# Turning h of the expert slots with ScalarE and VectorE moves and a VectorE block transposition, in place of TensorE

## The edit

In slots 1 to 29 TensorE no longer turns h. The rectification is done by 16 moves instead of one: each reads 32 partitions of `ps_s[0]` and every fourth block of 32 columns (256 in all), and writes them to another quarter of the partitions of `h_sb`, in contiguous columns. ScalarE makes the eight with a = 0, 1, VectorE the eight with a = 2, 3. One VectorE transposition of 32 x 32 blocks, from `h_sb` to `ps_s[1]`, then completes the turn. Slots 0 and 30 keep TensorE's transpositions. The orders of the slot bodies of ScalarE, VectorE and TensorE change with it.

```diff
--- before.py
+++ after.py
@@ -40,7 +40,12 @@
 GROUPS = ((0, T), (T, T + 2), (T + 2, T + 4), (T + 4, NT))
 W_OUT_AT = (6, 10, 12, 13)
 LAG = 3
+ACT_MOVES = [(a, g) for a in (0, 1) for g in range(Q)]
+DVE_MOVES = [(a, g) for a in (2, 3) for g in range(Q)]
 LATE = 2
+
+
+
 SURE = (SLOTS - LATE) * P
 LOADED = GROUPS[0][1] - 1
 
@@ -282,6 +287,7 @@
     xT_ready = sem("xT_ready")
     h_ready = sem("h_ready")
     relu_done = sem("relu_done")
+    relu_rest = sem("relu_rest")
     h_turned = sem("h_turned")
     hT_hi = sem("hT_hi")
     hT_ready = sem("hT_ready")
@@ -444,6 +450,15 @@
     def y_bank(i):
         return ps_s[0][:, 0:512] if last_slot(i) else ps_o[:, :]
 
+    def turned_by_pe(i):
+        return isinstance(i, int) and i in (0, SLOTS - 1)
+
+    def move_of(a, g):
+
+        rows, to = slice(a * (P // Q), (a + 1) * (P // Q)), slice(g * (P // Q), (g + 1) * (P // Q))
+        src = ps_s[0][rows, :].rearrange("p (c g j) -> p g c j", g=Q, j=P // Q)[:, g]
+        return h_sb[to, a * (FF // Q):(a + 1) * (FF // Q)].rearrange("p (c j) -> p c j", j=P // Q), src
+
     def quad_load(eng, par, row, g):
 
         quad = slice(g * (P // Q), (g + 1) * (P // Q))
@@ -928,11 +943,21 @@
 
             def hT_hi_out(i):
                 act.wait_ge(h_turned, i + 1)
+                if not turned_by_pe(i):
+                    act.wait_ge(slot_done, i + 1)
                 act.activation(hT_of(i)[:, 0, :], ps_s[1][:], ACT.Copy).then_inc(hT_hi, 1)
 
             def relu(i):
                 act.wait_ge(h_ready, i + 2)
-                act.activation(h_sb[:], ps_s[0][:], ACT.Relu).then_inc(relu_done, 1)
+                if has(i, 1):
+                    act.wait_ge(h_turned, i)
+                if turned_by_pe(i):
+                    last = act.activation(h_sb[:], ps_s[0][:], ACT.Relu)
+                else:
+                    for a, g in ACT_MOVES:
+                        to, src = move_of(a, g)
+                        last = act.activation(to, src, ACT.Relu)
+                last.then_inc(relu_done, 1)
 
             def store_y(i, par):
                 act.wait_ge(y_ready, i + 1)
@@ -955,20 +980,23 @@
             load_xg(3, 1, slot_rows(3))
 
             def act_slot(i, half, par, y, nxt):
-                hT_hi_out(i - 1)
-                if y:
-                    store_y(i - 2, par)
-                if not isinstance(i, int) or 1 < i + 1 < SLOTS:
-                    xT_hi_out(i + 1, 1 - par)
+                if isinstance(i, int) and i == 1:
+                    hT_hi_out(0)
                 relu(i)
                 if isinstance(i, int) and i == 2:
                     act.wait_ge(late_turned, 1)
                     act.activation(late_T[:].rearrange("p j s t -> p (j s t)"), late_bank, ACT.Copy).then_inc(late_ready, 1)
                 if not isinstance(i, int) or i + 3 < SLOTS:
                     load_xg(i + 3, 1 - par, slot_rows(i + 3))
+                if isinstance(i, int) and i == 1:
+                    xT_hi_out(2, 0)
+                hT_hi_out(i)
+                if not isinstance(i, int) or i + 2 < SLOTS:
+                    xT_hi_out(i + 2, par)
+                if not last_slot(i):
+                    store_y(i - 1, 1 - par)
 
             slots(act, act_slot)
-            hT_hi_out(SLOTS - 1)
 
             act.wait_ge(sure_ready, 1)
             act.wait_ge(one_eps_set, 1)
@@ -1237,6 +1265,8 @@
                 pe.wait_ge(split_done, e * CHUNKS + (CHUNKS if first else CHUNKS // 2))
                 if not isinstance(i, int) or i > 0:
                     pe.wait_ge(relu_done, i)
+                if has(i, 2):
+                    pe.wait_ge(relu_rest, i - 1)
                 for these in (((0, 0), (0, 1)), ((1, 0),)) if first else (((0, 0), (0, 1), (1, 0)),):
                     if these[0] == (0, 0) and first:
                         pe.wait_ge(xT_hi, 1)
@@ -1291,8 +1321,8 @@
             pe.wait_ge(tables_ready, 1)
 
             def pe_slot(i, half, par, y, nxt):
-                turn_h(i - 1)
                 if isinstance(i, int) and i == 1:
+                    turn_h(0)
                     keep_clock(3)
                 up(i, par)
                 if isinstance(i, int) and i == 2:
@@ -1711,6 +1741,22 @@
                     dve.wait_ge(xT_ready, i)
                 dve.transpose(chunks(ps_m[:, :]), quads(xg[:, par, :])).then_inc(x_turned, 1)
 
+            def relu_moves(i):
+
+                dve.wait_ge(h_ready, i + 2)
+                dve.wait_ge(h_turned, i)
+                for a, g in DVE_MOVES:
+                    to, src = move_of(a, g)
+                    last = dve.tensor_scalar(to, src, 0.0, None, ALU.max)
+                last.then_inc(relu_rest, 1)
+
+            def turn_h(i):
+
+                dve.wait_ge(relu_done, i + 1)
+                dve.wait_ge(relu_rest, i)
+                dve.wait_ge(hT_ready, i)
+                dve.transpose(chunks(ps_s[1][:]), quads(h_sb[:])).then_inc(h_turned, 1)
+
             def split_h(i):
                 dve.wait_ge(hT_hi, i + 1)
                 dve.tensor_tensor(hT_of(i)[:, 1, :], ps_s[1][:], hT_of(i)[:, 0, :].bitcast(F), ALU.subtract).then_inc(hT_ready, 1)
@@ -1740,15 +1786,26 @@
                                          in1=x2_first[:, j, :], op0=ALU.mult, op1=ALU.add).then_inc(x2_ready, 1)
 
             def dve_slot(i, half, par, y, nxt):
-                split_h(i - 1)
-                if not isinstance(i, int) or i + 1 < SLOTS:
-                    turn_x(i + 1, half + 2, 1 - par)
-                    split_x(i + 1, 1 - par)
+                more = not isinstance(i, int) or i + 2 < SLOTS
+                if isinstance(i, int) and i == 1:
+                    split_h(0)
+                if not last_slot(i):
+                    relu_moves(i)
+                if isinstance(i, int) and i == 1:
+                    turn_x(2, 0, 0)
+                if not last_slot(i):
+                    turn_h(i)
+                if isinstance(i, int) and i == 1:
+                    split_x(2, 0)
+                if more:
+                    turn_x(i + 2, half + 3 - par, par)
                 if not last_slot(i):
                     copy_y(i - 1, (i - 1) // 2, 1 - par)
+                split_h(i)
+                if more:
+                    split_x(i + 2, par)
 
             slots(dve, dve_slot)
-            split_h(SLOTS - 1)
             combine(0)
             copy_y(SLOTS - 2, (SLOTS - 2) // 2, (SLOTS - 2) % 2)
             for j in range(1, TB):
```

## The program it belongs to

```python
# x: 1536 tokens x 512; w1: 8 x 512 x 1024; w2: 8 x 1024 x 512
for e in range(E):
    for k in range(2):
        mask = top2[:, k] == e
        if not mask.any():
            continue
        h = np.maximum(x[mask] @ w1[e], 0.0)
        out[mask] += top2_w[mask, k, None] * (h @ w2[e])
```

## The kernel as it stood

| | us |
|---|---|
| median of 3 runs | 949.04 |
| lowest, highest | 946.74, 950.7 |
| span of the profiled execution | 944.4 |
| TensorE matmul busy | 917.8 (97%) |
| VectorE busy | 589.5 (62%) |
| ScalarE busy | 497.5 (53%) |
| GpSimd busy | 453.7 (48%) |
| TensorE granted clock, mean | 1.000 |

### Its profile

How to read it: one execution, slowest core, us unless ns; L and a number is a source line. 1 busy time by engine, 2 the same in 40 slices (tenths; PEclk the granted TensorE clock), 3 DMA queues, 4 the chain that set the end, 5 groups by cost and what they waited for, 6 DMA issues and landing times.

```text
span 944.4 us, 17996 instructions
## 1 busy us (share of the span) xinstructions
PE 917.8 (97%) x5592; PEld 791.2 (84%) x5593; DVE 589.5 (62%) x1247; ACT 497.5 (53%) x890; POOL 453.7 (48%) x365
## 2 busy tenths in 40 slices
PE   5999999999999999999999999999899999999998
PEld 4888888888877888888888888888799999999997
DVE  7889898899887222222222222222899778778776
ACT  4887778778752222222222222222677777777775
POOL 5633353335445646636544445514677553553221
PEclk9999999999999999999999999999999999999999
DMA  7884354443338798877958587825611110110000
GB/s 181 214 243 133 96 148 131 119 119 79 124 146 279 244 293 266 264 219 228 314 176 269 177 266 258 250 87 176 215 45 45 57 45 1 63 37 1 34 1 34
DMA packets 85206, 143.52 MB, mean 152 GB/s; under 512 B 12578, under 2 KB 44578, under 8 KB 84642
## 3 DMA queue, kind: packets, MB, share of 16 engines
q1 hardware_dynamic: 44240, 72.45, 25.4%
q0 software_dynamic: 19328, 54.53, 17.9%
q10 hardware_dynamic: 21586, 15.87, 6.1%
HBM read 122.90 MB, written 19.92 MB: 151 GB/s over the span
## 4 chain that ended last, share of the span: by engine, by line
PE 69%; DVE 15%; issue 5%; DMA 3%; POOL 3%; ACT 3%; DVEq 0%; ACTq 0%; POOLq 0%
PE ps_o L1275 17%; PE ps_s L1249 16%; PE ps_s L1345 13%; PE ps_t L1330 6%; DVE mx L1476 6%; PE ps_m L1330 3%; PE ps_s L1330 3%; PE ps_s L1260 3%; PE ps_t L1101 2%; DVE qm L1466 2%; DVE tile_t L1453 1%; PE ps_o L1114 1%; ACT prob L848 1%; PE ps_s L1092 1%; DVE km L1469 1%
## 5 line engine op out<-in xcount | busy, mean ns | idle before, releaser
L618 POOL TENSOR_TENSOR w_r<-raw,w_r 128x1024 f32 (+1 forms) x72 | 171.7, 2399 | 106.7 <-DMA raw<-in_moe_w 44.5
L1249 PE MATMUL ps_s<-w_r,xT 128*128 (+1 forms) x744 | 177.1, 394 | 0.1
L1275 PE MATMUL ps_o<-w_r,hT 128*128 x720 | 168.8, 390 | 0.7 <-POOL w_r L618 0.7
L1249 PEld LDWEIGHTS ps_s<-w_r,xT 128*128 128x128 f32 x744 | 137.4, 188 | 28.2 <-issue 0.8
L1275 PEld LDWEIGHTS ps_o<-w_r,hT 128*128 128x128 f32 x720 | 135.0, 188 | 29.1 <-issue 1.2
L1345 PE MATMUL ps_s<-w_r,g_r 128*128 128x512 f32 x549 | 137.4, 395 | 3.8 <-DVE g_r L1809 3.8
L1722 DVE COPY y_sb<-ps_o 128x512 f32<-128x512 f32 x30 | 20.7, 691 | 189.2 <-PE ps_o L1275 189.2
L1345 PEld LDWEIGHTS ps_s<-w_r,g_r 128*128 128x128 f32 x549 | 101.5, 188 | 23.0 <-issue 4.4
L779 POOL TENSOR_TENSOR m<-q,g_r 128x384 f32<-128x384 f32 x64 | 66.3, 1036 | 113.0 <-DVE g_r L1797 112.7
L931 ACT ACTIVATE hT<-ps_s 128x1024 fp32r<-128x1024 f32 x30 | 30.8, 1027 | 154.8 <-PE ps_s L1260 150.0
L848 ACT ACTIVATE prob<-ps_s,nb,sc 128x768 f32<-128x768 f32 x96 | 95.2, 992 | 18.4 <-DVE nb L1481 17.9
(11 more groups left out here) (278 smaller groups left out, 1538.9 us busy)
## 6 DMA issues: line engine op xcount, KB each, us to landing
w_r<-in_moe_w POOLq DMA_DIRECT2D x32, 1024.0 KB, 8.5
raw<-in_moe_w SPq DMA_DIRECT2D x56, 512.0 KB, 3.6
q_in<-in_q SPq DMA_DIRECT2D x56, 176.0 KB, 3.4
k_in<-in_k SPq DMA_DIRECT2D x56, 176.0 KB, 3.6
y_slots<-y_sb ACTq DMA_DIRECT2D x31, 256.0 KB, 3.9
xg<-x_slots ACTq DMA_DIRECT2D x118, 64.0 KB, 3.6
raw<-in_moe_w SPq DMA_DIRECT2D x16, 256.0 KB, 3.2
raw<-in_moe_w_in SPq DMA_DIRECT2D x8, 512.0 KB, 5.8
```

The lines of the kernel that those rows point to most:

```text
L618: pool.tensor_tensor(of_chunk(buf, 1, n), raw[:, par, :], of_chunk(buf, 0, n).bitcast(F), ALU.subtract).then_inc(split_done, 1)
L1249: mm = pe.matmul(ps_s[0][:, o * 512:o * 512 + 512], xT[:, par, part, c * P:c * P + P], w_r[:, buf, wpart, col:col + 512], start=(c == 0 an ...
L1275: mm = pe.matmul(y_bank(i), hT_of(i)[:, half, c * P:c * P + P], w_r[:, buf, whalf, col:col + DM], start=(c == 0 and half == 0 and whalf == 0),
```

## Measured

Faster: a run takes 2.6% less time than it did.

The changed kernel takes 924.44 us (median of 4 runs, 923.63 to 925.82) against 947.91 us (4 runs, 946.74 to 950.7) of the kernel before on the same chip: ratio 0.9741, 95% interval 0.9718 to 0.9764, 23.5 us faster. (The 949.04 us above is the median of the first three of these four runs of the kernel before.) The span of its profiled execution is 922.7 us (944.4 before).

What follows compares the result with a forecast made beforehand. TensorE was taken to bound the expert slots, the other engines waiting for it. From 949.0 us, 29 x 0.80 = 23.2 us of transpositions were removed and a 2 us once-only wait added: 928 us, range 922 to 938.

Steps and rivals of the forecast that it cites:

- The main cause: Expert slots: TensorE sets the pace at 11.80 us a slot; dropping its transpositions in 29 slots saves 23.2 us.
- The price of a slot: TensorE, first transposition of h to next up product, 509.12 to 509.92: 0.80 us saved a slot, all on the chain.
- The cost of the moves: Eight moves each: 3.1 us on ScalarE, 3.4 on VectorE, plus a 1.3 us block transposition; nothing new on the chain.
- The room that was left: Moves must end before the next up product overwrites their bank, within a 5.5 us down product; 1.8 us to spare.
- The other half of that step: Transposition, copy and subtraction end about 8 us after the up product, needed at 11 us, one slot later than before.
- The way to end slower: Strided moves cost 0.8 us, not 0.4: 6.65 us against 5.5, slot 0.3 us longer, about 960 us; chance of slower 0.06.
- The once-only wait of about 2 us in slot 1: Slot 1: x of slot 2 is now turned behind the moves, so TensorE waits about 2 us, once only.

## Afterwards

### Why the prediction was right

**The main cause.** TensorE sets the pace of the expert slots, and the change took the transpositions of h off it without giving it a new wait. A slot went from 11.79 to 10.88 us, 24.55 us over the 27 slots from 3 to 29, against a measured gain of 23.5 us (947.91 to 924.44). That this time is the gain, to within the interval, was shown by putting it back: with eight useless transpositions a slot on TensorE, and all else as changed, the kernel took 948.73 us, ratio 1.0005 to the kernel before (0.9985 to 1.0025), and with four 935.8 us, about half way. The new order of the other engines' work, with the turn left to TensorE, took 948.75 us and gains nothing. The prediction of 928 us (922 to 938) rests on this cause, and it was right.

**The price of a slot.** The prediction counted 0.80 us, from the start of the first transposition to the next product. It was 0.91 us. The step was right but short by one term: the up product that follows transpositions takes about 0.1 us more (5.56 us to the next product before, 5.44 after). This is not in the gap between two starts, only in the distance from slot to slot. It isn't of the transpositions either: with five extra moves on VectorE, the product behind a pause of TensorE took 5.57 us too. Of the 3.6 us by which the predicted 928 us lay above the result, 1.1 are its base, the median of three runs (949.04) where four gave 947.91. The other 2.3 or so are a forecast gain of 21.2 us against 23.5, and 27 x 0.11 = 3.0 us explains them to within the scatter.

**The cost of the moves.** The estimates from wider instructions, 0.39 us a move on ScalarE, 0.42 on VectorE and 1.3 us for the block transposition, measured 0.374, 0.425 and 1.26 us. A move over 32 partitions that writes to another quarter of them, reading every fourth block of 32 columns, costs what one would expect of a plain instruction of 256 columns, scaled from the rows of 512 and 1024 columns. Added up, the moves stand off TensorE's path: with them in place and the transpositions' time put back, the slot was 11.79 us long, as before the change. The Trainium skill ("VectorE: DVE Perf Modes", "The three transpose paths") says that VectorE's transposition turns 32 x 32 blocks, each for itself, and isn't one of 128 x 128; the 16 moves are what carries the blocks across the partition quarters. The kernel agrees: its one VectorE transposition of 128 x 1024 (1.26 us) completes the turn only behind those moves. The rule on the same page ("Rules for kernel authors") is to turn 128 x 128 on TensorE if PSUM may hold the result. Here the measurement decides against that rule: TensorE was the engine with no time left, and 184 us of other engines' work for 24 us of its own was a gain.

**The room that was left.** The prediction let the moves fit under one down product with some 1.8 us to spare. That was too much. Three more moves a slot, 1.28 us on VectorE, lengthened the slot by only 0.10 us; five lengthened it by 0.95. The true slack is 1.26 us, as 0.40 us pass between the end of the last move and the start of the product that waits for it. The forecast didn't need the difference; a kernel with moves of 0.6 us would have. The other half of that step held: the turned h was ready about 8 us after the up product and needed at 11. That it is needed "one slot later than before in the order" is not so: before and after, it is needed at the down product behind the next up product.

**The way to end slower.** The prediction priced moves of 0.8 us, 6.4 us a slot on VectorE, at 0.3 us more a slot than before, about 960 us. Eight extra moves make VectorE's work 6.8 us instead of 3.4, a little more than that case, and the kernel took 1007.62 us. The mechanism was right, the price too low. By the measured slack of 1.26 us, moves of 0.8 us would cost 8 x 0.375 - 1.26 = 1.74 us a slot, a slot of 12.6 us against 11.79, and by this estimate some 970 us. The hand-over of 0.40 us was left out of the step. The rest of the way to 1007.62 us is the 0.4 us a slot of longer moves (11 us), slots 1 and 2 (8 us), and what a pause brings with it, which the prediction put at nothing. With the eight extra moves TensorE pauses 1.9 to 2.2 us in every slot, and in nine of 27 it runs its next product partly at the lower level (7.32 us instead of 5.7; mean granted clock 0.96), about 16 us in all. A wait on TensorE can cost more than its own length. The Trainium skill ("TensorE: Matmul & The Clock Gate", "What's actually happening") gives the clock two levels, 1.2 and 2.4 GHz; the mean of 0.96 over these slots, and one of 0.66 over 10 us of the dense stage, fit stretches spent partly at either level.

**The once-only wait of about 2 us in slot 1.** It was there, 1.76 us (and 1.76 and 1.75 in two more profiles of the changed kernel), but mostly from another cause, so that the number came out near is in part luck. x of slot 2 was said to be late because it is turned behind the moves. It is, but its turn begins only 0.44 us later than before (305.42 against 304.98 us). Most of the wait was ScalarE's new order: it issued four DMAs before it copied the turned x. With that copy put first, TensorE waited 0.42 us. With the new order and no moves at all, slot 1 took 13.59 us, against 12.83 before the change and 13.79 after.

**What the two profiles alone would have told wrongly.** Their spans differ by 21.7 us, less than the medians, because the dense stage, untouched, took 282.5 us in one and 279.7 in the other. There TensorE waits 2.5 to 4.3 us for the first operand of its second product, and in eight of twelve profiles the clock fell behind that wait, also in one where TensorE turned h as before. The stage took 282.0 to 282.8 us where the mean clock of its first 20 us was 0.83, and 279.0 to 280.3 where it was 1.00. The execution profiled before the change had a mean granted clock of 1.000, the one after 0.996.

### What to carry to other kernels

When one engine sets the pace, price work by that engine alone: time that it doesn't spend is worth its full length as long as what replaces it ends, hand-over included, before the paced engine asks for it. Read the saving as the distance from one period to the next, not as the length of the instruction removed, since the neighbours change too. Before leaning on a slack, put a few extra instructions into it and see when the period grows; past that point a paused TensorE may also lose its clock (here at pauses of about 2 us a slot), and the price rises faster than the wait. Where an engine both issues DMAs and copies operands, put the copy that someone waits for ahead of the issues.

### What the runs showed of the hardware that was not expected

- The scatter between executions of one kernel goes with TensorE's clock. Of 44 executions of the kernel before, the fastest, 944.38 us, had a mean granted clock of 1.000, the slowest, 952.24 us, one of 0.991 (correlation -0.87); of 14 of the changed kernel, those at 0.998 took 922.58 and 923.63 us, those at 0.993 and 0.994 took 925.28 to 926.46 us. Two profiles are best compared at like clocks.
- Pauses of nearly one length had different outcomes at the start of the dense stage: 3.49 us on TensorE was followed by a mean clock of 0.83 over the first 20 us of the stage, 3.73 us in another version by 1.00, and 2.46 us by 0.91. In the slots with eight extra moves pauses of about 2 us were followed by a fall in some slots and not in others (nine of 14.6 to 14.9 us against 18 of 13.0 to 13.3). What decides is left open.
- Eight float32 transpositions of 128x128 hold TensorE 0.79 us, four hold it 0.35 us. The product of 24 matmuls behind either takes some 0.1 us longer than behind another such product (5.54 to 5.58 against 5.44), and so does the one behind a pause of 0.76 us (5.57). Why is left open.
- The last of the moves on VectorE and the start of the TensorE product that waits for it lie 0.40 us apart (504.13 to 504.53).
